# Another formula for the gate of the first FFN, with h read from PSUM in three banks

**Profile.** How to read it: one execution, slowest core, us unless ns; L and a number is a source line. 1 busy time by engine, 2 the same in 40 slices (tenths; PEclk the granted TensorE clock), 3 DMA queues, 4 the chain that set the end, 5 groups by cost and what they waited for, 6 DMA issues and landing times.

```text
span 940.5 us, 13929 instructions
## 1 busy us (share of the span) xinstructions
PE 887.3 (94%) x5010; PEld 826.4 (88%) x5010; DVE 655.8 (70%) x1185; ACT 437.0 (46%) x829; POOL 84.7 (9%) x45
## 2 busy tenths in 40 slices
PE   6778899999999999999887799999999999999998
PEld 5677799999999999999876799899899998999997
DVE  6799989999998998999888854444434444344343
ACT  3555556666666566666554542323323332332322
POOL 4434300000000000000233430000000000000000
PEclk8898999999999999999988999999999999999999
DMA  7323102111111111121122210001000001000000
GB/s 212 111 80 123 56 12 68 36 34 56 36 42 56 33 33 45 56 78 46 66 68 90 101 56 34 34 0 33 33 0 33 33 0 33 33 0 0 34 1 33
DMA packets 28382, 45.48 MB, mean 48 GB/s; under 512 B 2497, under 2 KB 11713, under 8 KB 28353
## 3 DMA queue, kind: packets, MB, share of 16 engines
q1 hardware_dynamic: 27392, 44.44, 14.7%
q10 hardware_dynamic: 960, 0.66, 0.4%
HBM read 35.65 MB, written 9.44 MB: 48 GB/s over the span
## 4 chain that ended last, share of the span: by engine, by line
PE 69%; DVE 24%; ACT 4%; issue 1%; DMA 1%; ACTq 0%; DVEq 0%
PE y_ps L354 33%; PE h_ps L329 11%; PE h_ps L331 11%; PE h_ps L330 11%; DVE gate_sb L666 6%; DVE gate_sb L655 3%; DVE gate_sb L663 3%; DVE gate_sb L670 2%; DVE gate_sb L662 2%; DVE gate_sb L653 2%; ACT gate_sb L486 2%; ACT gate_sb L488 1%; PE so_ps L278 1%; PE so_ps L307 1%; DVE g_lo L691 1%
## 5 line engine op out<-in xcount | busy, mean ns | idle before, releaser
L329 PE MATMUL h_ps<-x_hi,w_hi 128*128 (+1 forms) x768 | 258.8, 337 | 4.6 <-DVE gate_sb L670 3.7
L331 PE MATMUL h_ps<-x_hi,w_lo 128*128 (+1 forms) x768 | 258.5, 337 | 0.0
L330 PE MATMUL h_ps<-x_lo,w_hi 128*128 (+1 forms) x768 | 258.0, 336 | 0.0
L678 DVE TENSOR_SCALAR gate_sb<-h_ps 128x384 f32<-128x384 f32 x96 | 53.5, 558 | 203.4 <-PE h_ps L331 203.4
L503 ACT CAST g_hi<-gate_sb 128x384 fp32r<-128x384 f32 x192 | 99.0, 515 | 165.3 <-DVE gate_sb L670 91.4
L354 PE MATMUL y_ps<-g_hi,w_hi 128*128 128x384 f32 x384 | 141.5, 369 | 24.5 <-DVE g_lo L691 23.9
L329 PEld LDWEIGHTS h_ps<-x_hi,w_hi 128*128 128x128 f32 x768 | 145.2, 189 | 9.7 <-issue 4.5
L330 PEld LDWEIGHTS h_ps<-x_lo,w_hi 128*128 128x128 f32 x768 | 144.9, 189 | 4.1
L494 ACT ACTIVATE gate_sb<-gate_sb,half 128x384 f32<-128x384 f32 x96 | 59.2, 617 | 191.9 <-DVE gate_sb L678 191.9
L331 PEld LDWEIGHTS h_ps<-x_hi,w_lo 128*128 128x128 f32 x768 | 144.7, 188 | 0.0
L354 PE MATMUL y_ps<-g_lo,w_hi 128*128 128x384 f32 x384 | 134.7, 351 | 0.0
(11 more groups left out here) (94 smaller groups left out, 996.2 us busy)
## 6 DMA issues: line engine op xcount, KB each, us to landing
w_raw<-w_in SPq DMA_DIRECT2D x32, 256.0 KB, 2.7
w_raw<-w_out SPq DMA_DIRECT2D x32, 256.0 KB, 3.0
scratch<-y_sb SPq DMA_DIRECT2D x6, 768.0 KB, 3.3
att_in<-scratch SPq DMA_DIRECT2D x6, 768.0 KB, 4.3
att_in<-q_blocks SPq DMA_DIRECT2D x16, 256.0 KB, 2.8
att_in<-v_blocks SPq DMA_DIRECT2D x16, 256.0 KB, 2.7
att_in<-k_blocks SPq DMA_DIRECT2D x31, 128.0 KB, 3.0
out<-y_sb SPq DMA_DIRECT2D x5, 768.0 KB, 3.5
```

Of the source, the lines that this page charges most:

```text
L329: pe.matmul(bank, a_hi, b_hi, start=(k == 0), stop=False)
L330: pe.matmul(bank, a_hi, b_lo, start=False, stop=False)
L331: mm = pe.matmul(bank, a_lo, b_hi, start=False, stop=(k == KD - 1))
L678: dve.tensor_scalar(u_sb[:, b, :], h_ps[:, b, 0:TOK], -1.0, 1.0, ALU.max, ALU.min).then_inc(clip_made, 1)
```

**Old kernel.**

- median of 3 runs: 941.6 us (940.45 to 941.85)
- the profiled execution: 942.26 us, span 940.5 us
- PE busy: 887.3 us (94%)
- DVE busy: 655.8 us (70%)
- ACT busy: 437.0 us (46%)
- POOL busy: 84.7 us (9%)
- chain that ended last: PE 69%, DVE 24%, ACT 4%
- GpSimd's split of a chunk of weights (L794): 32 times, mean 2456 ns
- DVE clamp of u (L653), 160 to 420 us: mean 354 ns
- ACT exp of h (L479) and copy of h (L480), 160 to 420 us: mean 492 and 474 ns
- ACT ln (L486) and exp (L488), 160 to 420 us: mean 617 and 526 ns

**Reference program.**

```python
attn = softmax(q_c @ k_c.T / 8) @ v_c            # per chunk of 64 positions
x = attn_out.transpose(0, 2, 1, 3).reshape(2304, 512)
# first FFN
h = x @ w_in                                      # 2304 x 2048
sp = np.where(h > 20.0, h, np.log1p(np.exp(np.minimum(h, 20.0))))
g = h * np.tanh(sp)
x = g @ w_out
# second FFN
h = x @ w_in2
g = np.where(h >= 1, h, np.where(h <= -1, 0.0, (h + 1) ** 2 / 4))
return g @ w_out2
```

**Change tried.** The gate of FFN 1 is rewritten. Before, n = u (u + 2), r = 1 / (n + 2) by ln and exp, one Newton step, and g = h n r, with h copied from PSUM to SBUF by ACT. After, s = (1 + u)^2 by ACT's Square, r = 1 / (s + 1) by ln and exp in a scaled form, one Newton step, and g = h (1 - 2 r), with h read from PSUM by the last DVE instruction. `h_ps` has three banks in place of two, and a bank is released by g (`g_made`), no longer by the copy (`h_read`). The bank for this is `pt_ps`: attention's transposed probabilities now go into `so_ps`, the bank of its scores and values.

```diff
--- before.py
+++ after.py
@@ -42,9 +42,23 @@
 SCALE = 1.0 / HD ** 0.5
 LAST = 2 * TILES - 1
 EXP_20 = 485165195.40979
+ROOT_HALF = 0.5 ** 0.5
 
 
 LEAD = 3
+
+H_BANKS = 3
+
+
+def h_bank(s):
+
+    return 1 if s == CHUNKS - 1 else s % H_BANKS
+
+
+def h_before(s):
+
+    return {0: 4, 1: 2, 2: 4, CHUNKS - 1: 2}.get(s, H_BANKS)
+
 
 
 
@@ -87,8 +101,8 @@
         g_lo = sb("g_lo", [P, 2, TOK], F32R)
 
         gate_sb = sb("gate_sb", [P, 4 * 2 * TOK])
-        h_sb, u_sb, n_sb, e_sb = (gate_sb[:, 2 * TOK * i:2 * TOK * (i + 1)].rearrange("p (b n) -> p b n", b=2)
-                                  for i in range(4))
+        h_sb, u_sb, s_sb = (gate_sb[:, 2 * TOK * i:2 * TOK * (i + 1)].rearrange("p (b n) -> p b n", b=2)
+                            for i in range(3))
 
         y_sb = sb("y_sb", [P, XT])
 
@@ -100,13 +114,12 @@
         ident = sb("ident", [P, P])
         idle = sb("idle", [P, P])
         row = sb("row", [P, SUB, 4, HEADS])
-        two = sb("two", [P, 1])
+        root = sb("root", [P, 1])
         half = sb("half", [P, 1])
 
-        h_ps = psum("h_ps", [P, 2, 512])
+        h_ps = psum("h_ps", [P, H_BANKS, 512])
         y_ps = psum("y_ps", [P, 4, 512])
         so_ps = psum("so_ps", [P, 512])
-        pt_ps = psum("pt_ps", [P, 512])
 
         def place(q, k, v, prob_at, pt_at, so, pt, n):
             return Place(q.rearrange("p (r n) -> p r n", r=PAIRS),
@@ -115,7 +128,7 @@
                          pt_at.rearrange("p (r c h q) -> p r c h q", r=PAIRS, c=2, h=2), so, pt, row[:, n])
 
         home = place(att_in[:, 0:D], att_in[:, D:3 * D], att_in[:, 3 * D:4 * D], prob[:, :], pt_bd[:, :],
-                     so_ps[:, :], pt_ps[:, :], 0)
+                     so_ps[:, :], so_ps[:, :], 0)
 
 
         second = place(y_sb[:, 0:D], y_sb[:, D:3 * D], gate_sb[:, 0:D], gate_sb[:, D:2 * D], gate_sb[:, 3 * D:5 * D],
@@ -143,16 +156,14 @@
         bias_set = sem("bias_set")
         identity = sem("identity")
         h_done = sem("h_done")
-        h_read = sem("h_read")
         u_made = sem("u_made")
         u_clip = sem("u_clip")
-        n_made = sem("n_made")
         ln_made = sem("ln_made")
         r_made = sem("r_made")
         e_made = sem("e_made")
         f_made = sem("f_made")
-        hr_made = sem("hr_made")
         clip_made = sem("clip_made")
+        square_1 = sem("square_1")
         square_made = sem("square_made")
         g_made = sem("g_made")
         g_hi_made = sem("g_hi_made")
@@ -318,11 +329,9 @@
                 c = CHUNKS * T + s
                 if check_w:
                     pe.wait_ge(w_split, CHUNKS * layer + s + 1)
-                if free and layer == 0:
-                    pe.wait_ge(h_read, c - 1)
-                elif free:
-                    pe.wait_ge(g_made, c - 1)
-                bank = h_ps[:, s % 2, 0:TOK]
+                if free:
+                    pe.wait_ge(g_made, c + 1 - h_before(s))
+                bank = h_ps[:, h_bank(s), 0:TOK]
                 for k in range(KD):
                     a_hi, a_lo = w_hi[:, s, P * k:P * k + P], w_lo[:, s, P * k:P * k + P]
                     b_hi, b_lo = x_hi[:, bass.ds(x_off[k], TOK)], x_lo[:, bass.ds(x_off[k], TOK)]
@@ -416,7 +425,7 @@
             keep_busy(6)
             pe.wait_ge(x_split, SUB)
             for s in range(LEAD):
-                first_product(0, s, x_at(0), 0, check_w=True, free=(s >= 2))
+                first_product(0, s, x_at(0), 0, check_w=True, free=False)
             home_scores(SUB)
             tile(0, 0, first=True)
             with pe.Fori(1, TILES - 1) as T:
@@ -470,20 +479,23 @@
                     move = act.copy(y_sb[:, 0:2 * D].rearrange("p (i n) -> p i n", i=2), y_ps[:, 0:2, :])
                 move.then_inc(y_by_act, 1)
 
+
             def gate_1a(T, s, first):
 
                 c, b = CHUNKS * T + s, s % 2
                 act.wait_ge(h_done, c + 1)
                 if not (first and s < 2):
-                    act.wait_ge(g_split, c - 1)
-                act.activation(u_sb[:, b, :], h_ps[:, b, 0:TOK], ACT.Exp).then_inc(u_made, 1)
-                act.copy(h_sb[:, b, :], h_ps[:, b, 0:TOK]).then_inc(h_read, 1)
+                    act.wait_ge(g_made, c - 1)
+                act.activation(u_sb[:, b, :], h_ps[:, h_bank(s), 0:TOK], ACT.Exp).then_inc(u_made, 1)
 
             def gate_1b(T, s):
 
                 c, b = CHUNKS * T + s, s % 2
-                act.wait_ge(n_made, c + 1)
-                act.activation(u_sb[:, b, :], n_sb[:, b, :], ACT.Ln, bias=two[:, 0:1]).then_inc(ln_made, 1)
+                act.wait_ge(u_clip, c + 1)
+                act.activation(s_sb[:, b, :], u_sb[:, b, :], ACT.Square).then_inc(square_1, 1)
+                act.wait_ge(square_1, c + 1)
+                act.activation(u_sb[:, b, :], s_sb[:, b, :], ACT.Ln, bias=root[:, 0:1],
+                               scale=ROOT_HALF).then_inc(ln_made, 1)
                 act.wait_ge(ln_made, c + 1)
                 act.activation(u_sb[:, b, :], u_sb[:, b, :], ACT.Exp, scale=-1.0).then_inc(r_made, 1)
 
@@ -650,39 +662,35 @@
 
                 c, b = CHUNKS * T + s, s % 2
                 dve.wait_ge(u_made, c + 1)
-                dve.tensor_scalar(u_sb[:, b, :], u_sb[:, b, :], EXP_20, None, ALU.min).then_inc(u_clip, 1)
-                dve.wait_ge(u_clip, c + 1)
-                dve.scalar_tensor_tensor(n_sb[:, b, :], u_sb[:, b, :], 2.0, u_sb[:, b, :],
-                                         ALU.add, ALU.mult).then_inc(n_made, 1)
+                dve.tensor_scalar(u_sb[:, b, :], u_sb[:, b, :], EXP_20, 1.0, ALU.min, ALU.add).then_inc(u_clip, 1)
+
 
             def gate_1b(T, s):
 
                 c, b = CHUNKS * T + s, s % 2
                 dve.wait_ge(r_made, c + 1)
-                dve.tensor_tensor(h_sb[:, b, :], h_sb[:, b, :], u_sb[:, b, :], ALU.mult).then_inc(hr_made, 1)
-                dve.scalar_tensor_tensor(e_sb[:, b, :], n_sb[:, b, :], 2.0, u_sb[:, b, :],
+                dve.scalar_tensor_tensor(s_sb[:, b, :], s_sb[:, b, :], 1.0, u_sb[:, b, :],
                                          ALU.add, ALU.mult).then_inc(e_made, 1)
                 dve.wait_ge(e_made, c + 1)
-                dve.scalar_tensor_tensor(e_sb[:, b, :], e_sb[:, b, :], 2.0, n_sb[:, b, :],
+                dve.scalar_tensor_tensor(s_sb[:, b, :], s_sb[:, b, :], 4.0 * ROOT_HALF, u_sb[:, b, :],
                                          ALU.subtract, ALU.mult).then_inc(f_made, 1)
                 dve.wait_ge(f_made, c + 1)
-                dve.wait_ge(hr_made, c + 1)
-                dve.scalar_tensor_tensor(h_sb[:, b, :], e_sb[:, b, :], -1.0, h_sb[:, b, :],
-                                         ALU.mult, ALU.mult).then_inc(g_made, 1)
+                dve.scalar_tensor_tensor(h_sb[:, b, :], s_sb[:, b, :], 1.0, h_ps[:, h_bank(s), 0:TOK],
+                                         ALU.add, ALU.mult).then_inc(g_made, 1)
 
             def gate_2a(T, s):
 
                 c, b = CHUNKS * T + s, s % 2
                 dve.wait_ge(h_done, c + 1)
                 dve.wait_ge(g_split, c - 1)
-                dve.tensor_scalar(u_sb[:, b, :], h_ps[:, b, 0:TOK], -1.0, 1.0,
+                dve.tensor_scalar(u_sb[:, b, :], h_ps[:, h_bank(s), 0:TOK], -1.0, 1.0,
                                   ALU.max, ALU.min).then_inc(clip_made, 1)
 
             def gate_2b(T, s):
 
                 c, b = CHUNKS * T + s, s % 2
                 dve.wait_ge(square_made, c + 1 - CHUNKS * TILES)
-                dve.tensor_tensor(h_sb[:, b, :], h_ps[:, b, 0:TOK], u_sb[:, b, :], ALU.max).then_inc(g_made, 1)
+                dve.tensor_tensor(h_sb[:, b, :], h_ps[:, h_bank(s), 0:TOK], u_sb[:, b, :], ALU.max).then_inc(g_made, 1)
 
             def rest_of_g(T, s):
 
@@ -742,7 +750,7 @@
             dve.memset(idle[:, :], 0.0).then_inc(idle_zero, 1)
             dve.memset(home.k[0:HD, :, 1, :], 0.0).then_inc(zeros, 1)
             dve.memset(home.k[HD:P, :, 0, :], 0.0).then_inc(zeros, 1)
-            dve.memset(two[:, :], 2.0)
+            dve.memset(root[:, :], ROOT_HALF)
             dve.memset(half[:, :], 0.5).then_inc(bias_set, 1)
             for at in (home, second):
                 dve.memset(at.pt[0:HD, :, :, 1, :].rearrange("p r c q -> p (r c) q"), 0.0)
```

**After the run.** Change in run time: -3.3%.

The changed kernel took 909.51 us (median of four runs, 909.17 to 910.0) against 941.05 us for the kernel before on the same chip: a ratio of 0.9665, 95% interval 0.9653 to 0.9676. The profiled execution took 909.36 us with a span of 907.6 us, 32.9 us less than the span before.

A forecast was written before the change was run, and what follows sets the result against it. The prediction took TensorE to bound the middle tiles and the chain of waits through DVE the first and last tile. It summed 941.6 - 10 (tile 0) - 6.5 (last tile) to about 925 us, range 915 to 934.

The forecast's parts named there:

- two DVE instructions fewer: Gate of the first FFN: DVE loses the h times r product and the (u + 2) u product, 0.554 and 0.559 us.
- That a shorter gate buys almost nothing in the middle tiles: Middle of the first FFN: TensorE has no idle time, 159.74 us busy of 160, so a shorter gate gains almost nothing.
- That the two tiles with weights are bound by the loop through DVE: First and last tile: the chain of waits runs through DVE, 7.0 us per chunk in tile 0, 6.50 in the last.
- Some 2.2 us of waiting, which I expect to stay: Tiles with weights: one DVE instruction per period takes 2.6 to 2.7 us instead of 0.56 while GpSimd splits; wait unchanged.
- The sum of the last tile: Last tile, a latency loop: 1.04 us lost along the chain, Square's 0.5 us enters: 0.55 us over 12 chunks, 6.5 us.
- In tile 0 the sum: Tile 0, where DVE is busy without a gap: gains about 0.85 us over 12 chunks, 10 us.
- the 0.2 that come back: Gate on DVE: about 0.2 us returns, as instructions that overlapped now follow each other and the last reads PSUM.
- That what counts is how many DVE instructions go: Tile 0 and last tile: the gain was priced by the two DVE instructions removed, 10 and 6.5 us.
- The case named as a further 6 us, that the product reading PSUM doesn't wait for GpSimd: Gate beside GpSimd: if the product that reads PSUM doesn't wait, another 6 us are gained; no chance of its own given.
- That the banks bring nothing: Three h banks remove TensorE's wait on the copy, no cost in the trace; attention's one bank orders nothing new.
- The loss of 0.2 us on each middle chunk, the way to a slower kernel: Middle tiles: longer ACT chain outlasts TensorE's 4.7 us by 0.2 on some 60 chunks: 949 us; chance of slower 0.05.

**Why the prediction was wrong in size.**

The prediction gave 925 us (915 to 934) and the kernel took 909.5, against 941.05 before: 31.5 us faster, where 16.5 had been forecast. The direction and the place were right. Of the cause, the part that was priced, two DVE instructions fewer, covers about half of the gain. The other half is the wait for GpSimd, which was taken as unchanged and wasn't.

**The main cause.** GpSimd splits the weights during the first and the last tile of the first FFN, 2.4 us per chunk, and a DVE instruction that reads and writes SBUF only, issued meanwhile, doesn't end before the split has. In the last tile each period is therefore set by the split, which brings the caught DVE instruction to its end a fixed time after ACT's last exp (3.8 us with the old gate, 3.7 with the new one), and by what DVE and ACT still have to do behind it. The old gate had its third of four instructions caught, with the fourth, the clamp and another product left behind it. In the new gate the last instruction reads PSUM and passes during the split, the clamp is caught (or, in every second chunk, DVE's own split of a piece of x in front of it), and no product of DVE's is left behind it: 5.41 us per chunk in place of 6.50. In tile 0 the old gate kept DVE busy without a gap and had another instruction caught from chunk to chunk; the new one takes 1.06 us less per chunk. With the split cut to 16 of 1024 columns in both kernels (and TensorE reading the high parts of the weights for the low ones), the new gate leads by 8.6 us only (875.67 against 884.27), so 23 us need the split. And with the same instructions but the last one reading another operand of the same size from SBUF (h left out), the time is 923.75 us: 14.2 us of the gain hang on where one operand lies.

The Trainium skill states such a rule (SBUF — State Buffer, "Who interferes with whom"): a DVE instruction with two SBUF inputs, or in a two-port mode, and a GpSimd instruction that reads SBUF shut each other out for the length of the one that came first, and a DVE instruction with at most one SBUF input outside those modes isn't held. The traces agree: with one SBUF and one PSUM input, the last gate instruction took 0.553 to 0.556 us in 96 cases; with two SBUF inputs in its place, up to 2.64 us. The clamp, with a single SBUF input, took up to 2.28 us, so by that rule it would be in a two-port mode, which no trace shows.

**That a shorter gate buys almost nothing in the middle tiles: right.** Four tiles took 303.0 us before and 301.4 after.

**That the two tiles with weights are bound by the loop through DVE: right.** They hold 29.9 of the 32.9 us between the profiled spans.

**"Some 2.2 us of waiting, which I expect to stay": this is the step that failed.** The wait was taken as a constant that is added to a sum of instructions. It isn't one; its end is tied to ACT's exp in front, so work that gets done ahead of the caught instruction comes out of the wait. In the last tile it fell from 2.2 us (2.76 for an instruction of 0.56) to 1.6 (1.90 for 0.28). The sum of the last tile was 1.04 us for two DVE instructions, less 0.5 for Square: 0.55 per chunk over 12 chunks, 6.5 us. Measured were 1.09 us per chunk, since the missing 0.55 is just this wait, and 15.0 us: before, twelve chunks were held up, after, eleven, and the twelfth ran in 4.2 us like those without a split. In tile 0 the sum was 0.85 us over 12 chunks, 10 us (1.11 us for the two instructions less the 0.2 that come back would be 0.91); measured were 1.06 us per chunk and 14.9 us.

That it is this step, and not the price of the instructions, shows in the kernel whose last gate instruction reads SBUF. There that instruction is held up in the last tile (2.64 us for 0.56, so 2.1 us of waiting), and the sum comes out: 9.3 us in tile 0, 7.0 in the last tile, 923.75 us in all, where the prediction had 10, 6.5 and 925. That tile 0 comes out so near is partly luck: from chunk to chunk it is the clamp or the last instruction that is held up there, which the prediction didn't consider.

**That what counts is how many DVE instructions go: true only in part.** One instruction of 0.56 us put back in front of the new gate costs 29.5 us (939.04), nearly the whole gain, though the gate is then still one DVE instruction shorter than the old one. One of 0.55 us that reads PSUM, put near the end, costs 6.1 us (915.58). Where DVE has no gap left the count does matter: with the weights split by DVE itself, and no GpSimd beside the gate, the old gate took 904.42 us and the new one 881.98.

**The case named as a further 6 us, that the product reading PSUM doesn't wait for GpSimd: it was the case that came true,** and it was worth 14.2 us (in the profiled executions 5.6 in tile 0 and 8.1 in the last tile). The prediction kept it out of its sum and gave no reason.

**That the banks bring nothing: right.** Three banks with the old gate took 942.66 us against 941.19, the new gate with two banks 909.13 against 909.51.

**The loss of 0.2 us on each middle chunk, the way to a slower kernel: didn't occur.** ACT's work is 194.10 us in the four middle tiles, 188.76 before, and TensorE is busy through all 301.4 us of them.

**What to carry to other kernels.**

Where GpSimd and DVE meet in a loop, write down when the GpSimd instruction starts and which DVE instruction is caught by it; put DVE work in front of it, as long as that pushes no other instruction into the split, or let it read PSUM, and leave nothing behind it that another engine waits for. Then ask whether the GpSimd instruction is worth having: here DVE made the same low parts in 1.22 us per chunk in a gap of its own, and the kernel went from 909.5 to 882.0 us; cutting the GpSimd instruction in two gave 889.2. A reordering that helps beside GpSimd can cost elsewhere: the old gate with its product of h and r moved to third place gained 6.5 us in the last tile and lost 6.9 in the middle ones (938.35 us in all), so read it by stages.

**What was not expected of the hardware.**

DVE gets its turn between two GpSimd instructions that follow each other directly: with 512 columns each (1.32 and 1.39 us), the clamp took 0.86 us in place of 1.97 and ended 0.2 us after the first half, in every second chunk of the last tile; in the others it came later, met the second half and took 1.45. Whether that holds for more and shorter pieces wasn't tried.

An instruction already under way on DVE when the split begins isn't stretched: in the changed kernel the second gate instruction started 0.40 us before the split and took its usual 0.56 us; with one instruction put in front, the same one started 0.09 us after the split and took 2.70. That shift of half a microsecond made the chunk 1.15 us longer (6.57 us in place of 5.42).
